# First attention tiles: embeddings loaded transposed and scaled by one product, factor steps on GpSimd, three score tiles in a row, query remainder loaded ahead of the values

## The diff under test

- The host hands over one more array, `emb_t`: the raw embeddings already transposed, with zeros where `emb_2` has them. It is loaded straight into `emb_2`. `emb_x`, the eight transposes and the two copies are gone. A product of `ones` (8x128) with `factors` (the eight factors on a diagonal, twice) puts the factors on all partitions, and one DVE multiplication scales `emb_2`.
- The middle steps of the factors (three small operations) and `factors` are done on POOL; the maximum and the three reciprocals stay on DVE.
- The first tile's 128 query columns are loaded and split by themselves, the other 384 of the first half later; the first keys are split in two halves of 288.
- PE gets twelve matmuls whose results are not used (`keep_warm`, 128x512): three before and four after the tau matmul, five after score tile 2.
- The scale product stands after score tile 0; score tiles 1 and 2 follow each other.
- On SP the first queries' 384 columns come second, the remainder of pair 0's queries and `emb_t` come ahead of the values, behind a wait for those 384 columns; `vt_in` comes ahead of `v_in` for pair 0.
- ACT does the first exponential ahead of scaling the second keys. POOL starts pair 1's split only after three score tiles, since `qt[:, 1, :]` is what the first fillers read.

```diff
+FILLERS = (3, 4, 5)
...
+            def load_own(p):
                 if p == 1:
                     sp.wait_ge(s_et, 2)
...
             sp.dma_start(k_raw[:, 0, 0:SEQ], k[0, :, 0:SEQ]).then_inc(s_first_k, 16)
+            sp.dma_start(q_raw[:, 0, 128:MAIN], q[0, :, 128:MAIN]).then_inc(s_first_q, 16)
             sp.dma_start(k_raw[:, 0, SEQ:2 * SEQ], k[0, :, SEQ:2 * SEQ]).then_inc(s_k[0], 16)
+            sp.wait_ge(s_first_q, 16)
+            sp.dma_start(emb_2[:], emb_t.rearrange("p (h e) -> p h e", h=HEADS)).then_inc(s_emb_t, 16)
+            sp.dma_start(q_raw[:, 0, MAIN:Q_COLS], q[0, :, MAIN:Q_COLS]).then_inc(s_q[0], 16)
+            load_own(0)
             load_values(0)
...
+                if t == 0 and p:
+                    pe.wait_ge(s_split, 2 * p)
+                if g == 1:
+                    pe.wait_ge(s_split0, 4)
...
                 for half in range(2):
+                    if g == 0:
+                        pe.wait_ge(s_split0, half + 2)
...
-            def embeddings_t():
-
-                pe.wait_ge(s_const, 2)
-                pe.wait_ge(s_es, 9)
-                for n in range(HEADS):
-                    last = nc.tensor.transpose(o_ps[1][:, EXPERTS * n:EXPERTS * (n + 1)],
-                                               emb_x[:, n, :, :].rearrange("e s d -> e (s d)"), ident[0:EXPERTS, 0:EXPERTS])
-                last.then_inc(s_et, 1)
-
+            def embeddings_scale():
+
+                pe.wait_ge(s_es, 8)
+                nc.tensor.matmul(o_ps[1][:, 0:2 * EXPERTS], ones[:], factors[:].rearrange("e s n -> e (s n)"),
+                                 start=True, stop=True).then_inc(s_et, 1)
+
+            def keep_warm(n, dst, src):
+                for _ in range(n):
+                    nc.tensor.matmul(dst, src[:, 0:128], src[:, 0:PSUM_BANK], start=True, stop=True)
+
+            pe.wait_ge(s_filler, 1)
+            keep_warm(FILLERS[0], scores[2][:, 0, :], qt[:, 1, :])
             pe.wait_ge(s_ones, 1)
             pe.wait_ge(s_emb, 16)
...
+            keep_warm(FILLERS[1], scores[2][:, 0, :], qt[:, 1, :])
             for g in range(-2, STEPS + 2):
...
-                if g == -1:
-                    embeddings_t()
+                if g == -2:
+                    embeddings_scale()
+                if g == 0:
+                    keep_warm(FILLERS[2], o_ps[0][:], qt[:, 0, :])
                 if 0 <= g < STEPS:
                     probs_t(g)
...
-            nc.scalar.activation(kt_hi[:, 0, 0:SEQ], k_raw[:, 0, 0:SEQ], ACT.Copy, scale=k_scale[:]).then_inc(s_first_hi, 1)
+            for half in range(2):
+                keys = slice(HALF * half, HALF * (half + 1))
+                nc.scalar.activation(kt_hi[:, 0, keys], k_raw[:, 0, keys], ACT.Copy, scale=k_scale[:]).then_inc(s_first_hi, 1)
...
+            exp_tile(0)
             act.wait_ge(s_k_hi, 1)
             nc.scalar.activation(k_raw[:, 0, keys], k_raw[:, 0, keys], ACT.Copy, scale=k_scale[:]).then_inc(s_k_scaled, 1)
-            exp_tile(0)
             exp_tile(1)
...
+            V.memset(qt[:, 1, 0:PSUM_BANK].bitcast(F32), 1.0).then_inc(s_filler, 1)
...
+                by = o_ps[1][:, 0:2 * EXPERTS].rearrange("p (o n) -> p o n", o=1).broadcast_to([128, HEADS, 2 * EXPERTS])
+                V.tensor_tensor(emb_2[:], by, emb_2[:], ALU.mult).then_inc(s_emb_2, 1)
...
+            pool.wait_ge(s_es, 7)
+            pool.wait_ge(s_const, 2)
+            nc.gpsimd.tensor_scalar(factors[:], ident[0:EXPERTS, 0:EXPERTS].rearrange("e (o n) -> e o n", o=1)
+                                    .broadcast_to([EXPERTS, 2, EXPERTS]), es[:, 2:3], es[:, 3:4],
+                                    ALU.mult, ALU.mult).then_inc(s_es, 1)
...
+                if p == 1:
+                    pool.wait_ge(s_scores, 3)
```

More of the change, by code:

```diff
@@ L187, in attention @@
         emb_sb = nc.alloc_sbuf_tensor_at("emb_sb", [EXPERTS, FEAT + 2], F32, offset=weights.start)
-        emb_x = nc.alloc_sbuf_tensor_at("emb_x", [EXPERTS, HEADS, 2, D], F32, offset=weights.start + 4096)
+        factors = nc.alloc_sbuf_tensor_at("factors", [EXPERTS, 2, EXPERTS], F32, offset=weights.start + 4096)
         emb_2 = sb_hole("emb_2", [128, HEADS, 2 * EXPERTS])
@@ L199, in attention @@
         k_scale = sb("k_scale", [128, 1])
-        ones = sb("ones", [1, 128])
+        ones = sb("ones", [EXPERTS, 128])
         warm = sb("warm", [128, 1])
@@ L584, in mask_tile, with embeddings_scaled @@
                                        ALU.is_ge, ALU.mult).then_inc(s_prob, 1)
-            def embeddings_out():
+            def embeddings_scaled():
                 dve.wait_ge(s_et, 1)
-                dve.wait_ge(s_zero, 1)
-                for side in range(2):
-                    rows = slice(D * side, D * (side + 1))
-                    V.tensor_copy(emb_2[rows, :, EXPERTS * side:EXPERTS * (side + 1)],
-                                  o_ps[1][rows, 0:HEADS * EXPERTS].rearrange("p (h e) -> p h e", h=HEADS)).then_inc(s_emb_2, 1)
+                dve.wait_ge(s_emb_t, 16)
+                by = o_ps[1][:, 0:2 * EXPERTS].rearrange("p (o n) -> p o n", o=1).broadcast_to([128, HEADS, 2 * EXPERTS])
+                V.tensor_tensor(emb_2[:], by, emb_2[:], ALU.mult).then_inc(s_emb_2, 1)
             def sums_inv(p):
@@ L729, in _ @@
             V.reciprocal(es[:, 2:3], es[:, 1:2]).then_inc(s_es, 1)
-            dve.wait_ge(s_es, 3)
-            V.tensor_tensor(es[:, 2:3], es[:, 2:3], es[:, 0:1], ALU.mult).then_inc(s_es, 1)
-            dve.wait_ge(s_es, 4)
-            V.tensor_tensor(es[:, 2:3], es[:, 2:3], es[:, 1:2], ALU.add).then_inc(s_es, 1)
-            dve.wait_ge(s_es, 5)
-            V.tensor_scalar(es[:, 2:3], es[:, 2:3], 0.5, 1e-6, ALU.mult, ALU.add).then_inc(s_es, 1)
+            dve.wait_ge(s_tile_q, 16)
+            V.tensor_copy(qt[:, 0, 0:128], q_raw[:, 0, 0:128]).then_inc(s_tile_q_hi, 1)
+            dve.wait_ge(s_tile_q_hi, 1)
+            V.tensor_tensor(qt[D:128, 0, 0:128], q_raw[D:128, 0, 0:128], qt[D:128, 0, 0:128].bitcast(F32),
+                            ALU.subtract).then_inc(s_split0, 1)
+            dve.wait_ge(s_tau_done, 3)
+            for half in range(2):
+                keys = slice(HALF * half, HALF * (half + 1))
+                dve.wait_ge(s_first_hi, half + 1)
+                V.scalar_tensor_tensor(kt_lo[:, 0, keys], k_raw[:, 0, keys], k_scale[:], kt_hi[:, 0, keys].bitcast(F32),
+                                       ALU.mult, ALU.subtract).then_inc(s_split0, 1)
             dve.wait_ge(s_es, 6)
             V.reciprocal(es[:, 2:3], es[:, 2:3]).then_inc(s_es, 1)
-            V.reciprocal(es[:, 3:4], emb_sb[:, FEAT:FEAT + 1]).then_inc(s_es, 1)
-            dve.wait_ge(s_es, 8)
-            V.tensor_scalar(emb_x[:], emb_sb[:, 0:FEAT].rearrange("e (h s d) -> e h s d", h=HEADS, s=1)
-                            .broadcast_to([EXPERTS, HEADS, 2, D]), es[:, 2:3], es[:, 3:4], ALU.mult, ALU.mult).then_inc(s_es, 1)
+            dve.wait_ge(s_first_q, 16)
+            V.tensor_copy(qt[:, 0, 128:MAIN], q_raw[:, 0, 128:MAIN]).then_inc(s_first_q_hi, 1)
+            dve.wait_ge(s_first_q_hi, 1)
+            V.tensor_tensor(qt[D:128, 0, 128:MAIN], q_raw[D:128, 0, 128:MAIN], qt[D:128, 0, 128:MAIN].bitcast(F32),
+                            ALU.subtract).then_inc(s_split0, 1)
             max_tile(0)
+            embeddings_scaled()
             for g in range(STEPS + 2):
@@ L1820, in laid_out @@
     taus = [np.full((EXPERTS, 1), arrays.pop(name).item(), np.float32) for name in ("moe_tau", "tau")]
+    by_feature = np.zeros((2, D, HEADS, 2, EXPERTS), np.float32)
+    for side in range(2):
+        by_feature[side, :, :, side, :] = arrays["moe_expert_emb"].reshape(EXPERTS, HEADS, D).transpose(2, 1, 0)
     arrays["moe_expert_emb"] = np.concatenate([arrays["moe_expert_emb"]] + taus, axis=1)
```

58 lines of the change are left out of this document (28 added, 30 removed).

## The computation

```python
# q, k, v: (4, 8, 576, 64)
scores = scale * q @ k.T
thresh = max(scores) - tau
attn = softmax(where(scores >= thresh, scores, -1e9))
x = attn @ v                                  # (2304, 512) after reordering
xn = x / (norm(x) + 1e-6)
en = expert_emb / (norm(expert_emb) + 1e-6)   # expert_emb (8, 512)
logits = xn @ en.T / moe_tau
idx = argmax(logits)
h = max(x[idx == e] @ w1[e], 0)               # w1, w2 (8, 512, 1024), (8, 1024, 512)
y = gate * (h @ w2[e])
out = (silu(y @ w_gate) * (y @ w_val)) @ w_out   # 512 -> 1536 -> 512
```

## Baseline

| | us |
|---|---|
| median of 3 runs | 1099.17 |
| lowest, highest | 1099.0, 1103.73 |
| the profiled execution, its own time | 1101.64 |
| its span in the trace | 1100.1 |
| PE busy in the span | 1083.6 (99%) |
| DVE, ACT, POOL busy | 548.1, 499.6, 225.7 |

### Profiler output for the unedited kernel

How to read it: one execution, slowest core, us unless ns; L and a number is a source line. 1 busy time by engine, 2 the same in 40 slices (tenths; PEclk the granted TensorE clock), 3 DMA queues, 4 the chain that set the end, 5 groups by cost and what they waited for, 6 DMA issues and landing times.

```text
span 1100.1 us, 19289 instructions
## 1 busy us (share of the span) xinstructions
PE 1083.6 (99%) x6759; PEld 1005.0 (91%) x6760; DVE 548.1 (50%) x955; ACT 499.6 (45%) x880; POOL 225.7 (21%) x217
## 2 busy tenths in 40 slices
PE   7999999999999999999999999999999999999998
PEld 7999999999999778888888899999999999999997
DVE  5677767777777775555534445323323323223222
ACT  5777777877777744445433433221211212212212
POOL 3543446444431111112211100010000100100101
PEclk9999999999999999999999999999999999999999
DMA  5243234242312367555435232010010100100000
GB/s 202 77 162 114 83 123 156 86 159 94 108 37 66 123 225 250 186 195 191 160 120 189 78 105 97 1 59 1 1 58 1 46 14 1 58 1 1 29 1 29
DMA packets 36704, 101.31 MB, mean 92 GB/s; under 512 B 3016, under 2 KB 5320, under 8 KB 36624
## 3 DMA queue, kind: packets, MB, share of 16 engines
q1 hardware_dynamic: 30416, 78.29, 20.6%
q0 software_dynamic: 5904, 21.26, 5.7%
q10 hardware_dynamic: 304, 0.67, 0.2%
HBM read 85.26 MB, written 14.95 MB: 91 GB/s over the span
## 4 chain that ended last, share of the span: by engine, by line
PE 63%; DVE 1%; issue 1%; ACT 1%; ACTq 0%; POOL 0%; DVEq 0%
PE hb L1328 14%; PE hp L1273 10%; PE yp L1298 10%; PE hp L1346 9%; PE gp L1328 7%; PE vp L1328 7%; PE xb L1346 5%; PE hb L1291 1%; PE xb L1261 1%; PE yp L1313 1%; ACT w_hi L1454 0%; ACTq L1119 0%; DVE w_lo L1461 0%; DVE ht_lo L1608 0%; DVE r_row_b L1673 0%
## 5 line engine op out<-in xcount | busy, mean ns | idle before, releaser
L375 PE MATMUL o_ps<-v_in,prob_t 128*128 128x74 f32 (+1 forms) x1440 | 183.8, 275 | 0.0
L375 PEld LDWEIGHTS o_ps<-v_in,prob_t 128*128 128x128 f32 x1440 | 176.9, 194 | 0.2 <-ACT prob_t L450 0.2
L572 DVE TENSOR_REDUCE neg_max<-scores 128x1 f32<-128x576 f32 x144 | 109.1, 757 | 92.3 <-PE scores L334 91.4
L450 ACT ACTIVATE prob_t<-scores 128x640 f32<-128x640 f32 x144 | 101.9, 708 | 78.3 <-PE scores L344 77.5
L583 DVE SCALAR_TENSOR_TENSOR expo<-scores,thresh,expo 128x576 f32<-128x576 f32 x144 | 116.4, 808 | 0.0
L443 ACT ACTIVATE expo<-scores,neg_max 128x576 f32<-128x576 f32 x144 | 107.2, 744 | 2.2 <-DVE neg_max L572 2.2
L334 PE MATMUL scores<-kt_hi,qt 128*128 128x288 f32 x320 | 103.9, 341 | 4.4 <-DVE kt_lo L723 4.1
L344 PE MATMUL scores<-ident,expo 128*128 128x128 f32 x720 | 104.3, 276 | 0.2 <-DVE expo L583 0.2
L1248 POOL DMA_INDIRECT out<-stage,out_row x18 | 17.7, 983 | 398.0 <-ACT stage L1520 394.7
L1328 PE MATMUL hb<-f_xt_hi,w_hi 128*128 128x384 f32 x288 | 97.4, 338 | 0.0
L1328 PE MATMUL hb<-f_xt_hi,w_lo 128*128 128x384 f32 x288 | 96.6, 335 | 0.0
(11 more groups left out here) (303 smaller groups left out, 2413.1 us busy)
## 6 DMA issues: line engine op xcount, KB each, us to landing
stage<-in_moe_w SPq DMA_DIRECT2D x18, 1024.0 KB, 5.2
stage_more<-in_moe_w SPq DMA_DIRECT2D x14, 1024.0 KB, 9.0
q_raw<-in_q SPq DMA_DIRECT2D x15, 640.0 KB, 6.5
k_raw<-in_k SPq DMA_DIRECT2D x15, 576.0 KB, 5.2
v_in<-in_v SPq DMA_DIRECT2D x16, 370.0 KB, 3.0
ys<-y_out POOLq DMA_DIRECT2D x21, 256.5 KB, 3.3
vt_in<-in_vt SPq DMA_DIRECT2D x16, 320.0 KB, 2.9
stage<-in_moe_w_val SPq DMA_DIRECT2D x3, 1024.0 KB, 5.2
```

Source lines behind the costliest of these rows:

```text
L375: last = nc.tensor.matmul(dst, prob_t[:, g % 3, 128 * c:128 * (c + 1)], src, start=(c == 0), stop=(c == KEY_CHUNKS - 1))
L450: nc.scalar.activation(prob_t[:, g % 3, :], scores[g % 3][:].rearrange("p a c -> p (a c)")[:, 0:KEY_CHUNKS * 128], ACT.Copy).then_inc(s_pt ...
L572: V.tensor_reduce(neg_max[:, t:t + 1], scores[g % 3][:, :, 0:HALF], mybir.AxisListType.XY, ALU.max, negate=True).then_inc(s_max, 1)
```

## Timing with the edit

The kernel needs nearly the same time, 0.43% less.

| | before | changed |
|---|---|---|
| median, us | 1100.17 (8 runs) | 1095.69 (8 runs) |
| lowest to highest | 1098.69 to 1103.73 | 1093.25 to 1097.43 |
| profiled execution: time, span | 1101.64, 1100.1 | 1094.56, 1093.0 |
| values(3) starts, in that profile | 29.04 | 19.80 |

The ratio is 0.9957, with a 95% interval of 0.9944 to 0.9970. The medians differ by 4.5 us; the two profiled executions differ by 7.1. The forecast was 1093.0 with a range of 1090.2 to 1097.0, so the time lies in the range, 2.7 us above the forecast. It is above what the prediction calls its likeliest case (1090.2 to 1095), in the part of the range that had been added for rivals 1 and 4.

The account below looks back on a forecast made before the run. PE was taken to bound the kernel. values(0) 3.9 us earlier plus 4.7 us from three steps at 2.4 GHz made 8.6 us, from the profiled 1101.64 to 1093.0 us, range 1090.2 to 1097.

Parts of the forecast that it names:

- likeliest case: Whole kernel: clock up at about 10.5 us, time 1093.0 us, reaching from 1090.2 to 1095; chance 0.70.
- Rival 1: Clock rises late, at 13 to 24 us, because steps of small products end the dense stretch: 1094.5 to 1099 us; chance 0.14.
- Rival 4: New waits bind: late `v_in` or POOL's factors holding PE lose 2 to 4 us, 1095 to 1097 us; chance 0.06.
- The start: Tile 0 at about 5.9 us, not 7.99; tiles 1 and 2 from 7.45; first transposes between 10.55 and 11.6.
- The new wait: PE waits for POOL's `factors` between tiles 0 and 1; hidden with 0.1 us to spare, at most 0.6 us delay.
- The worse sum of up to 0.6 us: By the port lock, POOL's fourth factor operation waits for DVE's query operations until 7.4 us, costing at most 0.6 us.
- The clock: PE's dense early work raises it to 2.4 GHz between 7 and 12 us, taken as 10.5, instead of about 28.
- Rival 2: Fillers raise nothing and the clock's rise stays; the start alone gives 0.8 us: 1100.8 us; chance 0.05.
- The sum: Up to values(3): values(0) 3.9 us earlier, three following steps at 2.20 us give 4.7 more, together 8.6 us.
- what PE gains at the start is kept to the end: At 2.4 GHz only PE bounds a step (DVE's part 1.76 us of 2.20), so the early gain reaches the kernel's end.
- Rival 3: Slower: shifted bursts make the clock rise later, each microsecond past 28 costing 0.47; over 1104.7 us from about 36; chance 0.02.
- Rival 5: The clock rises before 8 us in most executions of before, and the median hides it: 1097 us; chance 0.03.

Follow-up runs that it names:

- the run with the tail: The changed kernel with six more unused 128x512 matmuls behind the attention's last values: 1094.26 us (6 runs), ratio to before 0.9946.
- the first group: Follow-up runs on one chip, with the kernel before beside them at 1099.57 us (29 runs); among them the changed kernel without fillers, 1099.13 us.

## Afterwards

### Why the prediction was right, and where not

**The start.** Tile 0 was put at 5.9, it came at 5.82; the products of tile 1 at 7.45, came at 7.56; the first transposes between 10.55 and 11.6, came at 10.18, since DVE began the first maximum at 7.18 (7.4 in the working). The seven fillers ended at 5.8, in time to hide: without them tile 0 started at 5.91. Loads were in time: `own_values(0)` and score tile 4 had no wait.

**The new wait.** POOL's factors were said to be hidden with 0.1 us to spare and a bound of 0.6. PE's product started at 7.21, its weight load behind an idle 0.42 us. The step was mis-sized: 0.80 us on POOL, not 0.3 to 0.5. It cost nothing, as shown above.
The exclusive port lock of which the Trainium skill speaks (SBUF — State Buffer, SBUF: two separate sides) keeps a POOL operation and one of DVE with two SBUF inputs from running together. The trace agrees on POOL's side: its steps end 0.05 us behind DVE's, and the same step took 0.18 or 0.47 us. The worse sum of up to 0.6 us did not come about, since the wait lay within the gap that the queries leave anyway.

**The clock.** I expected the rise between 7 and 12 and took 10.5; it came at 7.3 in the profile. That the gain comes by the fillers is shown: none and seven give no gain, five give most of it (2.8 of 4.5 us). By which of them the clock rises is not: it rose ahead of the five in the changed kernel, and after them in the run with five alone (13.6). The 7.3 was partly luck, as the same start rose at 11.1 in the run with the tail. That both a tight start and the fillers are needed I had not said. Rival 2 put the start at 0.8 us with five fillers at 1.2 GHz on its path; another sentence of the prediction says some 2 us for the earlier start. Without fillers the first transposes came 1.45 us earlier, and the median moved by 0.4 (the interval is from 0.8 us slower to 1.9 faster).
The Trainium skill (TensorE: Matmul & The Clock Gate, Part 1, What's actually happening) has activity release the throttle. That agrees in direction; taken as "any activity soon does" it doesn't: PE was busy from 7.99 to 27.7 us of before without a rise.

**The sum.** 8.6 us up to values(3), measured 9.24: 4.75 for 3.9 at values(0), from the earlier rise and mask, and 4.5 for 4.7 in the three steps, which took 6.83 and not 6.60, because the step of 17.35 took 2.45: in it PE waited 0.17 us for ACT behind the new pair's keys.

**What failed: "what PE gains at the start is kept to the end".** Two things are wrong in it. In the profile, 9.24 us at values(3) are 7.1 at the end: 0.4 go in two steps of the attention, 0.24 at 32.05 and 0.18 at 248.22, where PE's weight loads wait for DVE's mask, which starts late behind its threshold there (why, is not traced), and 1.5 between the last values (8.83 earlier) and the kernel's own unused matmuls behind the experts' first products (369.24 for 376.57, 7.33 earlier), where the clock fell. The last 0.26 go behind that. And in the median the baseline is not the profiled execution. The 29 runs of before beside the first group fall in two heaps, 17 from 1098.3 to 1099.8 and 12 from 1101.2 to 1104.5, and the profiled one, with its rise at 27.7, is of the later heap. The eight runs of before in the result split four and four, so that their median of 1100.17 lies between the heaps; against the medians of 29 runs (1099.6) the gain would be 3.9 us. I had this as a doubt (6.2 us against the median for 8.6 against the profile) and gave the number from the profile. With the measured 4.5 us the change stands below the 0.5% that I had given 0.66. So the forecast time is right in part because the range was wide: the gain on the median was put at 6.2 us, or 8.6 if the profile stood for it. The changed kernel's timed runs split too: those with a mean clock of 1.000 have 1093.25 to 1094.81, four of the five others 1096.6 to 1097.4, which is more than the drop's 1.5 us; they presumably rise later as well, as the run with the tail did in its profile (11.1 us), but none of them was profiled.

Rivals 3 and 4 did not come about. Rival 1, a late rise, did in part: not in the profiles of the changed kernel, but likely in its slower timed runs. Rival 5 may hold in a milder form, with the rise in before often nearer to 20 than 28 us: its earlier heap lies where the runs of the changed kernel without fillers lie, whose profile rose at 20.0. No profile of before is of that heap.

### What to carry to other kernels

Read TensorE's clock from the distance of matmuls, not from the clock line alone, and read it in more than one profile: one execution of a program with a rare event at its start can stand 2 us from the median. Unused matmuls paid here where they stood in time that PE would have waited away, and only with a tight start around them; seven of them alone at the very start gave nothing that could be measured. When a change is worth less in the median than in the profile, go through the places behind it where the engine stands idle, and see which clock it comes back with. And before an operation on POOL is called slow, see whether it ends just behind one of DVE.

### What the runs showed of the hardware

- The line of the granted clock reads full speed up to the first recorded rise, also while the 288-column matmuls stand 0.24 us apart.
- TensorE ran 20 us at 1.2 GHz while it was busy nearly without a gap, in steps of 4.16 us. In one program the rise came at 20.3 or 26.5 us.
- After an idle 2.03 us the clock fell for 3.4 us in about half of the executions, in the profile of the changed kernel 0.6 us after work had begun again; with 1.65 us of matmuls in that idle stretch none of 23 runs has the mean clock of 0.998 that goes with it. The 3.4 us at 1.2 GHz cost 1.5 us at their place in all nine profiles that have them.
- A POOL operation of 8x1 took 0.18 us, or 0.47 beside an operation of DVE with two SBUF inputs, and then ended 0.05 us behind it; DVE's operation took the same either way.
